# Eight rounds of experts: when w2 is issued, where the partner's tokens are turned, and how an expert's total is counted

**Trace summary.** One profiled execution on the slowest core, in us unless ns is written; L12 is line 12 of the kernel. 1 busy time (PEld: TensorE's weight loads), 2 busy tenths in 40 slices (PEclk: granted clock), 3 DMA queues, 4 the chain that ended last, 5 costly groups with the idle time before them and its releaser, 6 DMA issues.

```text
span 680.6 us, 13094 instructions
## 1 busy us (share of the span) xinstructions
PE 642.3 (94%) x5053; PEld 567.1 (83%) x5062; DVE 421.3 (62%) x1146; ACT 301.3 (44%) x704; POOL 199.9 (29%) x211
## 2 busy tenths in 40 slices
PE   7899999889999999997999999979999999999995
PEld 3788888557979998887998888879999889999994
DVE  6688887977657778943477798425587530025551
ACT  5677774102122565431126555312265652236662
POOL 8877770000011342221013431210134411023332
PEclk9799999999999999998999999989999999999998
DMA  7377753534180260028003500370054601000001
GB/s 243 141 246 248 250 186 124 203 103 171 56 261 3 78 239 1 2 52 313 1 2 122 196 1 1 94 271 1 1 186 134 223 1 47 0 1 1 0 1 46
DMA packets 31285, 72.37 MB, mean 106 GB/s; under 512 B 2940, under 2 KB 3000, under 8 KB 31224
## 3 DMA queue, kind: packets, MB, share of 16 engines
q1 hardware_dynamic: 27232, 60.69, 25.7%
q0 software_dynamic: 2048, 6.29, 3.1%
q10 hardware_dynamic: 1944, 4.56, 1.9%
HBM read 65.22 MB, written 6.32 MB: 105 GB/s over the span
## 4 chain that ended last, share of the span: by engine, by line
PE 83%; DVE 6%; POOL 4%; DMA 3%; issue 2%; ACT 2%; POOLq 0%; ACTq 0%; DVEq 0%
PE bank L1470 20%; PE bank L1481 20%; PE bank L1376 12%; PE bank L1383 12%; PE bank L1216 3%; DMA x_g<-x_rows,tok_next 3%; PE bank L1297 3%; DVE beats L857 3%; PE bank L1162 3%; PE bank L1237 2%; PE bank L1180 2%; PE bank L1331 1%; PE bank L1353 1%; PE bank L1278 1%; ACT o_t L613 1%
## 5 line engine op out<-in xcount | busy, mean ns | idle before, releaser
L544 POOL TENSOR_TENSOR wi_lo<-w_in,wi_hi 128x512 fp32r<-128x512 f32 x64 | 86.1, 1348 | 295.4 <-ACT wi_hi L669 295.4
L857 DVE TENSOR_SCALAR beats<-rank_row,key 128x512 bf16<-128x512 f32 (+11 forms) x173 | 106.2, 637 | 18.6 <-PE bank L1299 18.6
L1481 PE MATMUL bank<-wo_hi,g_lo 128*128 128x512 f32 x192 | 76.0, 396 | 0.0
L1481 PE MATMUL bank<-wo_lo,g_hi 128*128 128x512 f32 x192 | 75.7, 394 | 0.0
L1481 PE MATMUL bank<-wo_hi,g_hi 128*128 128x512 f32 x192 | 75.4, 393 | 0.0
L1127 DVE SCALAR_TENSOR_TENSOR g<-bank,g_neg 128x384 f32<-128x384 f32 x64 | 35.5, 555 | 59.2 <-ACT g_neg L722 59.2
L720 ACT ACTIVATE g_neg<-bank 128x384 f32<-128x384 f32 x64 | 31.4, 491 | 81.9 <-PE bank L1470 79.5
L604 ACT ACTIVATE prob<-neg_s,neg_max 128x260 f32<-128x260 f32 x96 | 49.1, 512 | 25.4 <-DVE neg_max L781 24.5
L1470 PE MATMUL bank<-y_hi,wi_hi 128*128 128x384 f32 x256 | 58.5, 350 | 0.3 <-DVE g L1127 0.3
L695 ACT ACTIVATE h_t<-bank 128x192 f32<-128x192 f32 x64 | 21.2, 331 | 78.1 <-PE bank L1376 78.1
L1470 PE MATMUL bank<-y_hi,wi_lo 128*128 128x384 f32 x256 | 55.3, 337 | 0.0
(11 more groups left out here) (165 smaller groups left out, 1374.4 us busy)
## 6 DMA issues: line engine op xcount, KB each, us to landing
w_a<-moe_w SPq DMA_DIRECT2D x8, 1024.0 KB, 6.3
w_a<-moe_w SPq DMA_DIRECT2D x4, 2048.0 KB, 13.0
w_b<-moe_w SPq DMA_DIRECT2D x8, 1024.0 KB, 5.2
w_b<-moe_w SPq DMA_DIRECT2D x4, 2048.0 KB, 13.9
k_raw<-k_t SPq DMA_DIRECT2D x11, 512.0 KB, 4.8
q_raw<-q_t SPq DMA_DIRECT2D x11, 512.0 KB, 3.9
w_in<-moe_w_in SPq DMA_DIRECT2D x8, 512.0 KB, 5.2
w_out<-moe_w_out SPq DMA_DIRECT2D x8, 512.0 KB, 4.8
```

What stands on the lines that cost most here:

```text
L544: nc.gpsimd.tensor_tensor(out=wi_lo[:, f % 2, :, :], in0=w_in[:, :, f * P:(f + 1) * P], in1=wi_hi[:, f % 2, :, :].bitcast(F32), op=ALU.sub ...
L857: return nc.vector.tensor_scalar(out=beats[:, c % 3, lo:hi], in0=rank_row[:, lo:hi], scalar1=key[:, c:c + 1], scalar2=None, op0=op)
L1481: last = nc.tensor.matmul(DOWN_BANK[t][:, :], a[:, f % 3, t * P:(t + 1) * P], w[:, f % 2, :], start=(f == 0 and n == 0), stop=(f == FC - 1 ...
```

**Timings so far.**

| what | value |
|---|---|
| time, median of three runs | 682.35 us (681.46 to 684.57) |
| the profiled execution's own time, and its span | 682.34 us, 680.6 us |
| mean granted clock of TensorE | 0.982 of full speed |
| busy over the span: TensorE, VectorE, ScalarE, GpSimd | 94%, 62%, 44%, 29% |
| chain that ended last, share of PE / of the gathers of x_g | 83% / 3% |
| products with w2 (L1383): idle before them for h_t, w_b / w_a | 0.9 us / 0.6 us |
| 312 to 322 us: PE busy, granted clock, DMA share | 5.71 us, 0.83, 0.84 |
| 446 to 456 us: PE busy, granted clock, DMA share | 5.86 us, 0.96, 0.86 |
| 32 matmuls of L1383 behind the turn: at 321.43 us, at 455.08 us, the usual time | 7.26 us, 6.88 us, 5.20 us |
| landing of a gather of x_g: min, median, max | 3.0, 3.7, 8.2 us |
| landing of w2 in buffer b, the slowest | 15.6 us |

**Task.**

```python
cap = N // E                                    # 192 tokens for each expert
for idx in np.argsort(-(x @ w_gate).flatten()): # best (token, expert) pair first
    tok, e = int(idx) // E, int(idx) % E
    if assigned[tok] >= 0 or counts[e] >= cap: continue
    assigned[tok] = e; counts[e] += 1
for e in range(E):
    out[mask] = np.maximum(x[mask] @ w1[e], 0.0) @ w2[e]   # 512 -> 1024 -> 512
...
h = x @ w_in; return (np.maximum(h, 0) + alpha * np.minimum(h, 0)) @ w_out
```

**Change tried.** SyncE waits for both gathers of a round before it issues that round's w2, in every round. The partner's tokens are turned behind product 10 of the even round, where it was product 9, and ScalarE copies them behind m == 2, where it was m == 1. The wait for the last part of h_t stands ahead of the last matmul of a w2 product, where it stood ahead of the first. LOADS becomes one more column block behind SLOTS, summed by the same matmuls.

```diff
-        SLOTS = bank[7][:, NT * (E + 1):NT * (2 * E + 1)].rearrange("p (t e) -> p t e", e=E)
-        LOADS = bank[7][:, NT * (2 * E + 1):NT * (2 * E + 1) + E]
+        IN_FRONT = bank[7][:, NT * (E + 1):NT * (E + 1) + (NT + 1) * E].rearrange("p (t e) -> p t e", e=E)
+        SLOTS, LOADS = IN_FRONT[:, 0:NT, :], IN_FRONT[:, NT, :]
...
                 if r >= 2:
                     sp.wait_ge(m_done, NM * (r - 1))
-                else:
-                    for k in range(TURNS):
-                        sp.wait_ge(gathered[r][k], 16)
+                for k in range(TURNS):
+                    sp.wait_ge(gathered[e][k], 16 * (r // 2 + 1))
                 sp.dma_start(w2[e][:, :, :], ...)
...
-                    if r in (2, 4, 6) and m == 1:
+                    if r in (2, 4, 6) and m == 2:
                         copy_x(r + 1)
...
-                nc.tensor.matmul(SLOTS, tri_before[:, :], assigned[:, :, :], start=True, stop=False, skip_group_check=True)
-                for t in range(NT - 1):
-                    nc.tensor.matmul(SLOTS[:, t + 1:NT, :], ones[:, :],
-                                     assigned[:, t:t + 1, :].to_broadcast([P, NT - 1 - t, E]),
-                                     start=False, stop=(t == NT - 2), skip_group_check=True)
                 for t in range(NT):
-                    last = nc.tensor.matmul(LOADS, ones[:, :], assigned[:, t, :], start=(t == 0), stop=(t == NT - 1))
-                last.then_inc(loads_counted, 1)
+                    nc.tensor.matmul(IN_FRONT[:, t + 1:NT + 1, :], ones[:, :],
+                                     assigned[:, t:t + 1, :].to_broadcast([P, NT - t, E]),
+                                     start=(t == 0), stop=False, skip_group_check=True)
+                nc.tensor.matmul(SLOTS, tri_before[:, :], assigned[:, :, :], start=False, stop=True, skip_group_check=True)\
+                  .then_inc(loads_counted, 1)
...
                 if k == EC:
-                    pe.wait_ge(h_copied, EC * (r + 1))
                     pe.wait_ge(w2_loaded[e], 16 * (j + 1))
...
+                        if k == EC and f == EC - 1:
+                            pe.wait_ge(h_copied, EC * (r + 1))
                         last = nc.tensor.matmul(into, w2[e][:, f, m * P:(m + 1) * P], h_t[e][:, f, :],
...
-                    if k == 9 and j:
+                    if k == EC + 2 and j:
                         turn_tokens(2 * j + 1)
```

**Forecast.** TensorE was taken as the bound from 180 us on, stopping for x_g in rounds 3 and 5. Savings of 8.4 + 3.7 + 2.2 + 1.3 = 15.6 us, less perhaps 1 us, gave 667.5 us, range 664.5 to 672.5.

**After the run.** Run time went down by 2.3%.

The changed kernel takes 667.25 us (median of four runs, 666.26 to 667.85), the kernel before 683.45 us beside it. The ratio is 0.9765, with a 95% interval of 0.9735 to 0.9795: 16 us faster, 14 to 18 us by the interval. The profiled execution took 667.12 us, with a span of 665.3 us.

What follows compares the result with a forecast made beforehand.

Steps and rivals of the forecast that it cites:

- w2, queued ahead of the gather, makes it late: Round 3: the second gather takes 8.20 us, a median one 3.7 us, with 4 MB of w1 and w2 queued before it.
- The forecast of 3.7 to 5 us: Round 3, second gather: with w2 held and only w1 ahead by 312 us, it lands in that time, by 317 us.
- The turn comes when the tokens are there: Round 3: the gather lands by 317 us; the turning, one product of 2.6 us later, comes at about 318.2 us.
- 8.4 us of stops and 3.7 us of slow products: Rounds 3 and 5: TensorE's four waits for x_g and the slow products behind, at a lower granted clock, should both go.
- w2 is early enough: Issued at about 317 us, w2 lands before its first use near 334 us, even in its slowest 15.6 us.
- The prediction's way to a slower kernel: Late w2 stops TensorE 2.5 us in six rounds, 2 us slow products each: 27 us more, 694 us; chance of slower 0.02.
- Eleven counting matmuls fewer in each round, 2.2 us: Counts: two groups of 0.29 and 0.30 us become about 0.3 us, saving 2.2 us in eight rounds.
- The wait for h_t, 1.3 us: First w2 product: waiting for the last h_t behind seven matmuls saves about 1.3 us of the page's 1.5 us.
- 1 us for waits that come up behind: Whole kernel: perhaps 1 us taken off the summed saving of 15.6 us for waits that come up behind.

**Why the prediction was right.**

The kernel was 16 us faster (683.45 to 667.25 us) mainly because TensorE no longer stops for the partner's tokens in rounds 3 and 5. These stops and what hung on them were 12.9 of the 17.3 us that the chains of the two kernels (each the work that ended last, followed back) show; the counting matmuls were 1.9 us and the later wait for h_t 2.5 us. With w2's hold and the later turn but neither small part the kernel took 670.0 us where before took 683.3 us (ratio 0.9828), with the two small parts alone 678.8 us (ratio 0.9944).

- **w2, queued ahead of the gather, makes it late.** Shown. With w2 held and nothing else changed, the second gather of round 3 landed in 5.14 us instead of 8.20 us, and the kernel took 673.2 us. With w2 issued early and only the turn later it still took 7.97 us. The forecast of 3.7 to 5 us, with only w1 still ahead of the gather, was slightly low. And w1 was no longer ahead of it: w1 had landed at 312.8 us, as the gather was issued, and the DMA engines stood still from 312.5 to 313.0 us. What ran beside the gather was the rank row; that it makes the difference to the 3.5 us of round 1 is likely, but no run tests it. The rank row gained as foreseen: VectorE waited 0.2 us for it in round 3 instead of 4.4 us.
- **The turn comes when the tokens are there.** Shown. From the products ahead of the gather in round 3 to the next round's first product the kernel now takes 14.94 us, where it took 21.90 us. Both parts were needed for a stretch without a wait; each alone left one stop of up to 1.3 or 1.5 us in either round. They overlap, since both shorten the same stops: 9.8 us and 7.4 us alone, 11.8 us together, and taking w2's hold out of the changed kernel cost 5.0 us.
- **8.4 us of stops and 3.7 us of slow products.** The slow products were put down to the clock, and that is shown: with matmuls of zeros in the stops of the old kernel the 32 matmuls behind took 5.20 us instead of 7.26 and 6.88 us, at a granted clock of 1.00 instead of 0.66, and 2.7 us were saved although the gathers were as late as before. Traffic was not it: the DMA share was 0.02 while the matmuls were slow. The two terms were 12.1 us and measured 12.9 us; most of the rest is the turning itself, whose two halves in round 3 took 0.46 and 1.11 us around the stop and 0.98 us together without it.
- **w2 is early enough.** Shown, with its margin: issued at 318.0 us, it landed 8.3 us ahead of its first use at 335.2 us. Issued 7.1 us later in rounds 3 and 5 it was 1.0 us ahead and the time was no worse (664.7 us); issued there behind the round's sixth product it stopped TensorE twice for 5.2 us and took 15.5 us from the gain. The prediction's way to a slower kernel, w2 late for its first use, is real, but begins some 8 us behind where the change puts it.
- **Eleven counting matmuls fewer in each round, 2.2 us.** They came to 8 x 0.24 = 1.9 us.
- **The wait for h_t, 1.3 us.** Sized too low: 2.5 us. The prediction took most of the profile page's idle time of 1.5 us and left out what a gap does to the matmuls behind it: 32 took 5.44 us instead of 5.20 us in round 6, and 8 took 1.54 us instead of 1.41 us in rounds 0, 1, 3 and 5.
- **1 us for waits that come up behind.** No new wait came up in rounds 3 and 5. The 2 us missing in the profiled execution lie up to the first pass of the last network, where the change does nothing, and vary from one execution to another. They offset the terms that were sized low. So it is in part luck that 667.5 us came so near to 667.25 us: the saving forecast was 14.9 us (from 682.35 us), the measured one is 16 us, and the kernel before took 683.45 us beside it and not 682.35 us.

What is not settled: by what rule the DMA engines share between w2's transfer and the gather. Only the landings are shown, not the order of the packets. In the kernel before, the second gather of round 3 landed at 320.3 us and the w2 issued 6.8 us ahead of it at 320.8 us, so the gather was done only when w2 all but was.

**What to carry to other kernels.**

When TensorE waits for a small transfer, look at which large ones were issued just ahead of it and when those are first used. If they land long ahead of that use (w2 landed at 320.8 us and was first used at 341.7 us in the kernel before), let them wait for the small one, and find by one or two deliberately late issues where the margin ends. Two cures for one stop need not add, so test each alone and both together before summing. A stop can cost more than its length, by the clock behind it: 7.4 us for 5.3 us, 12.1 us for 8.4 us; single stops of 1.3 us cost no clock here.

**What the runs showed of the hardware.**

- A gather of tokens landed in 3.7 us (the median of all sixteen in the kernel before). The second one of an odd round, 256 KB, took 3.5 us in round 1; 5.1 to 5.3 us in round 3 with w2 held, beside the rank row and with w1 already landed; and 7.4 to 8.2 us in round 3 in the kernels that issue w2's 2 MB ahead of it, although GpSimd issued the one and SyncE the other. The copy of the rank row to all partitions (768 KB), issued by ScalarE, took 8.3 us behind w2 and 3.9 to 4.4 us in the other rounds of the kernel before. The Trainium skill, "DMA: Bandwidth & Descriptors", section "Issuing engines are not separate DMA queues", says that DMAs of all issuers run on the same 16 engines and interleave; these rows agree.
- With two stops of 1.2 and 3.1 us the granted clock fell to 0.50 (32 matmuls in 7.26 us), and it stayed low with the DMA engines all but idle (share 0.02). After single stops of 1.3 us it stayed at 1.00 (5.20 us), and after stops of up to 1.7 us it fell in one round (16 matmuls in 4.01 us) and not in others (2.60 us).
- A wait that the profile calls "issue" was one for VectorE's read of a PSUM bank, which the next product writes: it ended 0.1 us behind that read, after 2.65 us. VectorE was late with it because it had waited 5.11 us for a DMA.
